# Routing steps interleaved and moved, and three late tiles instead of two handed to expert 0 by one-hot products

## The chip, the cores and the metric

One core of one Trainium2 chip. The metric is the device time of one execution in microseconds (us), as the median of several runs.

## The reference

Three layers on 1,536 tokens (2 batches of 768), all in float32: a decayed linear attention (8 heads of 48), a mixture of 8 experts (top 1, capacity 384) and a dense MLP.

```python
for t in range(S):                                  # attention
    state = alpha[:, :, t, :, None] * state + k_t (outer) v_t
    y[:, :, t] = q_t @ state
x = y as 1536 x 384
logits = x @ w_gate; expert_idx = argmax(logits)    # w_gate 384 x 8
gate_w = softmax(logits)[expert_idx]
# token i gets the next free row of its expert (capacity 384), in token order
h = maximum(disp @ w1, 0); y = h @ w2               # w1 8 x 384 x 1024, w2 8 x 1024 x 384
out[i] = gate_w[i] * y[expert_idx[i], pos[i]]
h = x @ w_in; g = h * clip(h + 3, 0, 6) / 6; out = g @ w_out   # 384 x 2048, 2048 x 384
```

## The kernel before

The attention runs over 12 tiles of 128 tokens, in chunks: VectorE makes the decay scans, the masking and the state, GpSimd scales keys and queries, ScalarE copies out of PSUM, TensorE does the products. The routing (the choice of an expert, the softmax weight, the rank within the expert, the slot) is woven into it in six parts, `PARTS`; the last four parts have one tile each. ScalarE multiplies a tile's rows by their weights, and GpSimd scatters them by indirect DMA into `slots_x` in DRAM, from where an expert's rows are read back. For expert 0, SyncE reads its 232 rows once the tiles before the late ones (`LATE`, two of them) have been scattered; the late tiles' rows come into the same PSUM banks by products with one-hot matrices (`to_slots`, row by slot, holding the weight). The first expert's products start when both are summed and split into a high and a low part. After that the experts and the MLP run with TensorE nearly without gaps. `keep_busy` are matmuls whose results nobody reads.

Of the kernel before, what the change touches and what calls it, by code (L numbers as in the profile page):

```python
# [10 lines left out]
ALU = mybir.AluOpType  # L11
ACT = mybir.ActivationFunctionType
AX = mybir.AxisListType
P = 128


def build_program(nc, qk, alpha, v, w_gate, w1, w2, w_in, w_out, out, *, cap):
# [9 lines left out]
    SLOTS = BR  # L27
# [16 lines left out]
    LATE = (NT - 2, NT)  # L44
# [15 lines left out]
    with ExitStack() as ctx:  # L60
# [75 lines left out]
        assert NG * MT == NT and (2 * NH - 1) * GR + EN <= LATE[0] * DM and 2 * NH * GR <= NT * DM  # L136
# [17 lines left out]
        to_slots = [probs[0][0][:, n * EN:(n + 1) * EN] for n in range(2)]  # L154
# [12 lines left out]
        desc = view(NT * E)  # L167
        top = view(NT)
        best = view(NT)
        first_slot = view(NT)  # L170
# [30 lines left out]
        a_padded = sem("a_padded")  # L201
        qk_padded = sem("qk_padded")
# [3 lines left out]
        gate_padded = sem("gate_padded")  # L206
# [162 lines left out]
        def _(sp):  # L369
            def load_tile(i):  # L370
                if i < 3:
                    sp.wait_ge(a_padded, i + 1)
                for j in range(1 if i == 0 else 2):
                    sp.dma_start(heads(a_in[i % 3], j), alpha[j, :, i, :])\
                        .then_inc(a_loaded[i % 3], 16)
                if i < 3:
                    sp.wait_ge(qk_padded, i + 1)
# [32 lines left out]
            sp.wait_ge(gate_padded, 1)  # L410
# [26 lines left out]
            sp.wait_ge(const_ready, 4)  # L437
# [66 lines left out]
        def _(pool):  # L504
            pool.memset(qk_in[0], 0.0).then_inc(qk_padded, 1)
            pool.memset(ones[:, :], 1.0)
            pool.memset(zrow, 0.0).then_inc(fill_ready, 1)
            pool.memset(qk_in[1], 0.0).then_inc(qk_padded, 1)
            pool.memset(ident[:, :], 0.0)
            pool.memset(causal, 0.0)  # L510
            pool.memset(turner, 0.0).then_inc(const_step, 1)
            pool.memset(qk_in[2], 0.0).then_inc(qk_padded, 1)
# [3 lines left out]
            cz = causal.rearrange("p (h t) -> p h t", t=P)  # L516
            pool.affine_select(out=cz, in_=cz, compare_op=ALU.is_gt, fill=1.0, base=0,
                               pattern=[[0, NPAIR], [-1, P]], channel_multiplier=1).then_inc(const_ready, 1)
            tz = turner[:, :, 0:BW]
            pool.affine_select(out=tz, in_=tz, compare_op=ALU.not_equal, fill=1.0, base=0,  # L520
                               pattern=[[0, NPAIR], [-1, BW]], channel_multiplier=1).then_inc(gate_padded, 1)
            pool.memset(tri[:, :], 0.0).then_inc(const_step, 1)
            pool.iota(desc.rearrange("p (t e) -> p t e", e=E), pattern=[[0, NT], [-1, E]], base=E,
# [7 lines left out]
            pool.wait_ge(const_step, 2)  # L531
            pool.affine_select(out=tri[:, :], in_=tri[:, :], compare_op=ALU.is_ge, fill=1.0, base=0,
                               pattern=[[-1, P]], channel_multiplier=1).then_inc(const_ready, 1)
# [19 lines left out]

            keys_and_queries(1)
# [4 lines left out]
            pool.wait_ge(zeroed, 16 * (E + 1))  # L559
            for part, (a, b) in enumerate(PARTS):  # L560
                pool.wait_ge(slots_ready, part + 1)
                for i in range(a, b):
                    if i < LATE[0]:
                        pool.wait_ge(x_gated, i + 1)
                        source = x_rows[:, i, :]
                    else:
                        pool.wait_ge(late_gated, i - LATE[0] + 1)
                        source = x_late[i - LATE[0]]
                    pool.indirect_dma_start(
                        out=slots_x, out_offset=bass.IndirectOffsetOnAxis(ap=slot[:, i:i + 1], axis=0),  # L570
                        in_=source, in_offset=None,
                        bounds_check=E * SLOTS - 1, oob_is_err=False)\
                        .then_inc(late_scattered if i >= LATE[0] else scattered, 16)

# [26 lines left out]
        def _(act):  # L601
# [57 lines left out]
            act.wait_ge(a_padded, 1)  # L659
            act.dma_start(heads(a_in[0], 1), alpha[1, :, 0, :]).then_inc(a_loaded[0], 16)  # L660
            act.wait_ge(qk_padded, 1)
# [4 lines left out]
            for n in range(2):  # L666
                for j in range(2):
                    act.activation(by_pair(probs[n][j]), zeros, ACT.Copy).then_inc(probs_cleared, 1)
                if n == 0:
                    act.activation(state.rearrange("p (h c) -> p h c", c=BW), zeros[:, :, 0:BW], ACT.Copy)\  # L670
                        .then_inc(state_cleared, 1)
            copy_keys(0)
# [32 lines left out]
            copy_logits(NT - 1)  # L705
            copy_x(NT - 1)
            gate_rows(4, (LATE[0],))
# [103 lines left out]
        def _(dve):  # L811
# [10 lines left out]
            def prepare(i, between=None):  # L822
# [14 lines left out]
                if between is not None:  # L837
                    choose(between)
# [41 lines left out]
            def choose(part):  # L880
                a, b = PARTS[part]
                dve.wait_ge(lg_copied, b)
                if b < NT:
                    link(dve.tensor_reduce(by_tile(lg, a, b), by_pairs[:, a * NPAIR * E:b * NPAIR * E]
                                           .rearrange("p (t h e) -> p t e h", h=NPAIR, e=E), AX.X, ALU.add))
                link(dve.tensor_reduce(top[:, a:b], by_tile(lg, a, b), AX.X, ALU.max))
                link(dve.tensor_tensor(by_tile(ranked, a, b), by_tile(lg, a, b), wide(top, a, b), ALU.is_ge))
                link(dve.tensor_tensor(by_tile(ranked, a, b), by_tile(ranked, a, b), by_tile(desc, a, b), ALU.mult))
                link(dve.tensor_reduce(best[:, a:b], by_tile(ranked, a, b), AX.X, ALU.max))
                dve.tensor_tensor(by_tile(onehot[:, :], a, b), by_tile(desc, a, b), wide(best, a, b), ALU.is_equal)\  # L890
                    .then_inc(onehot_ready, 1)
                dve.tensor_tensor(by_tile(eq, a, b), by_tile(lg, a, b), wide(top, a, b), ALU.subtract)\
                    .then_inc(shifted_logits, 1)
                dve.tensor_scalar(first_slot[:, a:b], best[:, a:b], -float(SLOTS), float(E * SLOTS), ALU.mult, ALU.add)

            def weigh(part):
                a, b = PARTS[part]
                dve.wait_ge(exp_done, part + 1)
                link(dve.tensor_reduce(den[:, a:b], by_tile(eq, a, b), AX.X, ALU.add))
                link(dve.tensor_scalar(den[:, a:b], den[:, a:b], 1e-9, None, ALU.add))  # L900
                dve.reciprocal(gate[:, a:b], den[:, a:b]).then_inc(gates_ready, 1)

            def place_tokens(part):
                a, b = PARTS[part]
                dve.wait_ge(ranks_done, part + 1)
                dve.wait_ge(onehot_ready, part + 1)
                dve.tensor_tensor(sub[:, a * E:b * E], rank_at[part][:, 0:(b - a) * E], onehot[:, a * E:b * E], ALU.mult)\
                    .then_inc(ranks_read, 1)
                dve.wait_ge(ranks_read, part + 1)
                link(dve.tensor_reduce(rank[:, a:b], by_tile(sub, a, b), AX.X, ALU.add))  # L910

                dve.tensor_scalar(over[:, a:b], rank[:, a:b], float(cap), float(E * SLOTS), ALU.is_ge, ALU.mult)
                link(dve.tensor_tensor(place[:, a:b], rank[:, a:b], first_slot[:, a:b], ALU.add))
                if a < LATE[0]:
                    dve.scalar_tensor_tensor(out=slot[:, a:b], in0=place[:, a:b], scalar=float(E * SLOTS - 1),
                                             in1=over[:, a:b], op0=ALU.min, op1=ALU.max).then_inc(slots_ready, 1)
                else:
                    dve.scalar_tensor_tensor(out=place[:, a:b], in0=place[:, a:b], scalar=float(E * SLOTS - 1),
                                             in1=over[:, a:b], op0=ALU.min, op1=ALU.max).then_inc(late_placed, 1)

            def place_late(part):
# [7 lines left out]


                link(dve.tensor_scalar(spot[:, a:a + 1], place[:, a:a + 1], float(EN), float(E * SLOTS), ALU.is_lt, ALU.mult))
# [582 lines left out]
```

## Time and profile before

| what | value |
|---|---|
| median of 3 runs | 433.65 us (432.55 to 433.68) |
| the profiled execution's own time | 434.1 us |
| its span in the profile | 432.3 us |
| TensorE matmul busy | 413.6 us, 96% |
| VectorE busy | 251.8 us, 58% |
| ScalarE busy | 204.1 us, 47% |
| GpSimd busy | 71.6 us, 17% |
| mean granted TensorE clock | 0.987 of full speed |

The span is that of one profiled execution, on the chip; its own time is beside it. In the slices of the page the granted clock is below 9 tenths in only two of 40, both between 75 and 98 us, where the attention hands over to expert 0.

### The profile page before, as it was taken

To read this page: it belongs to the slowest core of one execution; us is meant where nothing else is said; L and a number is where in the kernel's file an instruction comes from. 1 tells how busy PE (TensorE), PEld (TensorE's weight loads), DVE (VectorE), ACT (ScalarE), POOL (GpSimd) and SP (SyncE) were. 2 spreads that over 40 slices of the span, in tenths; PEclk is the share of its full clock that TensorE was granted. 3 is DMA by queue.
4 is the path that set the end of the run, shared out by engine and by line. 5 is a ranking of instruction groups with operands and counts; after the bars stand their busy time and mean duration, and the time that the engine had idled before them with its cause. 6 is when DMAs were issued, how large, how long until landed. Compare 5 with 4: busy or idle time off the path is not lost.

```text
span 432.3 us, 7960 instructions
## 1 busy us (share of the span) xinstructions
PE 413.6 (96%) x3094; PEld 380.6 (88%) x3094; DVE 251.8 (58%) x455; ACT 204.1 (47%) x371; POOL 71.6 (17%) x82
## 2 busy tenths in 40 slices
PE   7799798799999999999999999999999999999995
PEld 4588687689999999999998999898999998999895
DVE  8999998878776676676773554323423332433330
ACT  3355667347556555665753553325333324333231
POOL 7444337500000000000005600003000003000003
PEclk9999999689999999999999999999999999999999
DMA  7999972376885765865785000001000001000001
GB/s 149 273 314 336 313 226 99 131 264 216 278 261 154 245 206 195 255 185 189 237 257 193 0 2 0 0 2 73 2 0 2 0 0 75 0 2 0 2 0 76
DMA packets 35544, 56.30 MB, mean 130 GB/s; under 512 B 4813, under 2 KB 23232, under 8 KB 35509
## 3 DMA queue, kind: packets, MB, share of 16 engines
q1 hardware_dynamic: 33397, 50.84, 38.0%
q0 software_dynamic: 1920, 4.68, 2.9%
q8 instruction: 24, 0.39, 0.4%
q10 hardware_dynamic: 192, 0.30, 0.3%
q14 instruction: 11, 0.09, 0.1%
HBM read 44.04 MB, written 11.81 MB: 129 GB/s over the span
## 4 chain that ended last, share of the span: by engine, by line
PE 80%; DVE 7%; issue 4%; POOL 3%; DMA 3%; ACT 1%; SPq 1%; DVEq 0%; POOLq 0%
PE bank L1317 12%; PE bank L1318 12%; PE bank L1316 12%; PE bank L1460 7%; PE bank L1458 7%; PE bank L1459 7%; PE bank L1337 4%; PE bank L1339 4%; PE bank L1338 4%; DVE w_lo L936 2%; DMA arena<-slots_x 2%; DVE arena L854 1%; DVE bwd L830 1%; PE bank L1177 1%; DMA arena<-qk 1%
## 5 line engine op out<-in xcount | busy, mean ns | idle before, releaser
L1116 DVE SCALAR_TENSOR_TENSOR arena<-arena,bank 128x512 f32<-128x512 f32 x48 | 33.0, 687 | 87.6 <-ACT arena L797 87.5
L936 DVE TENSOR_TENSOR w_lo<-raw,w_hi 128x1536 fp32r<-128x1536 f32 x40 | 70.3, 1757 | 19.3 <-ACT w_hi L719 19.3
L797 ACT ACTIVATE arena<-bank,bias 128x512 f32<-128x512 f32 x48 | 33.0, 688 | 75.9 <-PE bank L1318 75.8
L1460 PE MATMUL bank<-w_hi,hid_lo 128*128 128x384 f32 x192 | 64.7, 337 | 0.0
L1458 PE MATMUL bank<-w_hi,hid_hi 128*128 128x384 f32 x192 | 64.6, 337 | 0.0
L1459 PE MATMUL bank<-w_lo,hid_hi 128*128 128x384 f32 x192 | 64.5, 336 | 0.0
L1317 PE MATMUL bank<-x_lo,w_hi 128*128 128x512 f32 x144 | 56.9, 395 | 0.0
L1318 PE MATMUL bank<-x_hi,w_lo 128*128 128x512 f32 x144 | 56.6, 393 | 0.0
L1316 PE MATMUL bank<-x_hi,w_hi 128*128 128x512 f32 x144 | 56.4, 391 | 0.0
L1316 PE MATMUL bank<-xt_hi,w_hi 128*128 128x232 f32 x192 | 54.6, 284 | 0.1
L1337 PE MATMUL bank<-hid_hi,w_hi 128*128 128x232 f32 x192 | 53.3, 278 | 0.2 <-DVE hid_lo L1044 0.2
L719 ACT ACTIVATE w_hi<-raw 128x1536 fp32r<-128x1536 f32 x36 | 53.3, 1482 | 0.0
L1339 PE MATMUL bank<-hid_lo,w_hi 128*128 128x232 f32 x192 | 52.9, 276 | 0.0
L1318 PE MATMUL bank<-xt_hi,w_lo 128*128 128x232 f32 x192 | 52.9, 275 | 0.0
L1120 DVE SCALAR_TENSOR_TENSOR hid_lo<-arena,hid_hi 128x512 fp32r<-128x512 f32 x48 | 33.2, 693 | 33.5 <-ACT hid_hi L800 33.5
L1317 PE MATMUL bank<-xt_lo,w_hi 128*128 128x232 f32 x192 | 52.7, 274 | 0.0
L1338 PE MATMUL bank<-hid_hi,w_lo 128*128 128x232 f32 x192 | 52.6, 274 | 0.0
L800 ACT ACTIVATE hid_hi<-arena 128x512 fp32r<-128x512 f32 x48 | 30.3, 632 | 37.3 <-DVE arena L1116 37.3
L592 POOL DMA_INDIRECT out<-arena,token_at x12 | 11.7, 979 | 172.2 <-ACT arena L790 168.6
L739 ACT ACTIVATE hid_hi<-bank 128x232 fp32r<-128x232 f32 x64 | 23.2, 364 | 32.5 <-PE bank L1318 32.5
L1458 PEld LDWEIGHTS bank<-w_hi,hid_hi 128*128 128x128 f32 x192 | 36.1, 188 | 1.9
L1459 PEld LDWEIGHTS bank<-w_lo,hid_hi 128*128 128x128 f32 x192 | 36.1, 188 | 1.7
(145 smaller groups left out, 766.1 us busy)
## 6 DMA issues: line engine op xcount, KB each, us to landing
raw<-w SPq DMA_DIRECT2D x32, 768.0 KB, 4.7
arena<-qk SPq DMA_DIRECT2D x22, 192.0 KB, 5.1
slots_x<-arena SPq DMA_DIRECT2D x8, 384.0 KB, 6.8
raw<-w_in SPq DMA_DIRECT2D x4, 768.0 KB, 4.3
raw<-w_out SPq DMA_DIRECT2D x4, 768.0 KB, 5.4
arena<-slots_x SPq DMA_DIRECT2D x7, 384.0 KB, 4.9
arena<-v SPq DMA_DIRECT2D x12, 192.0 KB, 5.9
out<-arena SPq DMA_DIRECT2D x1, 2304.0 KB, 15.5
```

Source lines behind the costliest of these rows:

```text
L719: act.activation(w_hi[w][:, n, :], raw[:, n, :], ACT.Copy).then_inc(w_hi_ready, 1)
L936: dve.tensor_tensor(w_lo[w][:, n, :], raw[:, n, :], w_hi[w][:, n, :].bitcast(F32), ALU.subtract)\
L1120: dve.scalar_tensor_tensor(out=hid_lo[f % NH][:, :], in0=product[f % 2], scalar=1.0 / 6.0, in1=hid_hi[f % NH][:, :].bitcast(F32), op0=ALU. ...
L1316: pe.matmul(bank_, hi, hi_in, start=(kc == 0), stop=False)
L1317: pe.matmul(bank_, hi, lo_in, start=False, stop=False)
L1318: return pe.matmul(bank_, lo, hi_in, start=False, stop=(kc == KC - 1))
L1337: pe.matmul(bank_, hi, h_hi, start=(f == 0), stop=False)
L1338: pe.matmul(bank_, lo, h_hi, start=False, stop=False)
L1339: last = pe.matmul(bank_, hi, h_lo, start=False, stop=(f == FE - 1))
L1458: pe.matmul(bank_, h_hi, hi, start=(f == 0), stop=False)
L1459: pe.matmul(bank_, h_hi, lo, start=False, stop=False)
L1460: last = pe.matmul(bank_, h_lo, hi, start=False, stop=(f == FM - 1))
```

## The change

- The first tiles' decays come padded from the host, so the three VectorE memsets of `a_in` and the waits on them go; the constants of GpSimd are made in another order (the mask by an iota and a Relu on ScalarE, the turner by a ScalarE copy), and VectorE clears `qk_in[1]`.
- `choose`, `weigh` and `place_tokens` become one function `route`, in which the steps of up to three parts alternate; `desc` and `first_slot` give way to `key`, whose minimum is the slot offset, so that a step is saved.
- The choice of part 1 moves from within the scans of tile 11 to ahead of the mask of tile 10. The first low-part split of expert 0's weights moves one tile earlier; the second moves behind the split of expert 0's rows.
- GpSimd starts four scatters inside the attention loop, two after tile 9 and two after tile 10.
- `LATE` takes in tile 9 as well: three late tiles, nine scattered ahead of the reading of expert 0's rows.
- TensorE ranks part 3 ahead of the turn of tile 10; `keep_busy` at the hand-over shrinks from 3 to 1 and from 5 to 4.

```diff
-    LATE = (NT - 2, NT)
+    LATE = (NT - 3, NT)
...
-        x_late = [base[:, rows_at + (ET + n) * DM:rows_at + (ET + n + 1) * DM] for n in range(2)]
+        x_late = [base[:, rows_at + (ET + n) * DM:rows_at + (ET + n + 1) * DM] for n in range(2)] + [qk_in[0][:, 0:DM]]
...
         @block.gpsimd
+                if i == 9:
+
+                    pool.wait_ge(zeroed, 16 * (E + 1))
+                    pool.wait_ge(slots_ready, 1)
+                    scatter(0)
+                    scatter(1)
+                if i == 10:
+                    scatter(2)
+                    scatter(3)
...
         @block.scalar
+            gate_rows(4, (NT - 2,))
             copy_x(NT - 1)
-            gate_rows(4, (LATE[0],))
...
         @block.vector
+            def route(weighed=None, placed=None, chosen=None):
+                w, p, c = (None if part is None else PARTS[part] for part in (weighed, placed, chosen))
...
+                if w:
+                    dve.wait_ge(exp_done, weighed + 1)
+                    w_step = step(dve.tensor_reduce(den[:, w[0]:w[1]], by_tile(eq, *w), AX.X, ALU.add))
+                if c:
+                    if b < NT:
+                        dve.wait_ge(dve_step, c_step)
+                    c_step = step(dve.tensor_reduce(top[:, a:b], by_tile(lg, a, b), AX.X, ALU.max))
+                if p:
+                    dve.wait_ge(ranks_read, placed + 1)
+                    p_step = step(dve.tensor_reduce(rank[:, p[0]:p[1]], by_tile(sub, *p), AX.X, ALU.add))
...
-            pad(0)
-            dve.memset(inverse_at_start, 0.0)
             link(dve.memset(ones_at_end, 0.0))
             dve.memset(segments(ones_at_end)[:, :, P], 1.0).then_inc(scans_ready, 1)
-            pad(1)
-            pad(2)
-            dve.wait_ge(scans_ready, 1)
-            dve.wait_ge(a_padded, 3)
+            dve.memset(inverse_at_start, 0.0).then_inc(scans_ready, 1)
+            dve.memset(qk_in[1], 0.0).then_inc(qk_padded[1], 1)
+            dve.wait_ge(scans_ready, 2)
...
             for i in range(NT):
+                if i == 9:
+                    route(chosen=1)
+                    update_state(i)
                 if i + 1 < NT:
                     mask(i + 1)
...
                 if i == 10:
-                    weigh(2)
-                    place_tokens(2)
-                    choose(3)
+                    route(weighed=2, placed=2, chosen=3)
+                    split_lo(0, 0, 0)
                 if i == 11:
-                    weigh(3)
-                    place_tokens(3)
-                    split_lo(0, 0, 0)
-                    choose(4)
-                    weigh(4)
-                    place_tokens(4)
-                    place_late(4)
+                    route(placed=3)
+                    route(weighed=3, chosen=4)
+                    gather_late(3)
                 if i + 3 < NT:
-
-                    prepare(i + 3, 1 if i == 8 else None)
-            split_lo(0, 0, 1)
-            choose(5)
-            weigh(5)
-            place_tokens(5)
-            place_late(5)
+                    prepare(i + 3)
+            route(weighed=4, placed=4)
+            gather_late(4)
+            route(chosen=5)
+            redirect_late(3)
+            redirect_late(4)
+            route(weighed=5, placed=5)
+            gather_late(5)
+            redirect_late(5)
...
             for c in range(KC):
                 turn_lo(0, 0, c, free_bank[c])
+            split_lo(0, 0, 1)
             split_lo(0, 0, 2)
...
         @block.tensor
+                if i == 11:
+                    pe.wait_ge(ranks_read, 3)
+                    ranks_before(3)
+                    ranks_within(3)
                 if i >= 1:
                     rows_and_logits(i - 1)
...
             pe.wait_ge(x_copied, NT - 1)
-            keep_busy(3, rows_turn_bank)
+            keep_busy(1, rows_turn_bank)
             last_logits(NT - 1)
             last_rows(NT - 1)
+            pe.wait_ge(ranks_read, 4)
+            late_rows(LATE[0])
+            late_rows(LATE[0] + 1)
             pe.wait_ge(ranks_read, 5)
             ranks_before(5)
-            late_rows(LATE[0], (0, 1))
             ranks_within(5)
-            late_rows(LATE[0], (2,))
...
             pe.wait_ge(x_copied, NT)
-            keep_busy(5, last_rows_bank)
+            keep_busy(4, last_rows_bank)
```

## Rows read from the trace of the kernel before

**Rows 1.** Timeline of VectorE, start: start us, us busy, engine, instruction, idle before

```profile
4.43 1.23 DVE L830 TENSOR_TENSOR_SCAN bwd<-arena 128x516 f32<-128x516 f32 x1 [0.73 <-DMA arena<-alpha]
```

**Rows 2.** Waits of TensorE: us in total, times, longest us

```profile
PE bank L1236 <- DVE onehot L890: 2.3, 1, 2.3
```

**Rows 3.** Chain that ended last, 58 to 100 us: start us, us, what

```profile
76.60 1.67 DVE w_lo L936
...
83.22 1.75 PE bank L1249 x4
...
86.26 1.62 PE bank L1222 x5
87.88 2.10 PE bank L1249 x6
...
95.64 0.30 PE bank L1337
```

**Rows 4.** Stretches of the hand-over: busy us by engine, granted clock, DMA share, GB/s

```profile
84.00:86.00 2.00, 2.00 (x14) 1.43 (x13) 1.55 (x13) 1.03 (x3) 0.98 (x1) 0.50 0.58 183
```

More of the change, by code:

```diff
@@ L200, in build_program @@
         back_ready = sem("back_ready")
-        a_padded = sem("a_padded")
-        qk_padded = sem("qk_padded")
+        causal_ready = sem("causal_ready")
+        turner_ready = sem("turner_ready")
+        qk_padded = [sem(f"qk_padded{r}") for r in range(3)]
         scans_ready = sem("scans_ready")
@@ L552, in keys_and_queries, with scatter @@
                 scale_queries(pool, i)
+            def scatter(i):
+                if i < LATE[0]:
+                    pool.wait_ge(x_gated, i + 1)
+                    source = x_rows[:, i, :]
+                else:
+                    pool.wait_ge(late_gated, i - LATE[0] + 1)
+                    source = x_late[i - LATE[0]]
+                pool.indirect_dma_start(
+                    out=slots_x, out_offset=bass.IndirectOffsetOnAxis(ap=slot[:, i:i + 1], axis=0),
+                    in_=source, in_offset=None,
+                    bounds_check=E * SLOTS - 1, oob_is_err=False)\
+                    .then_inc(late_scattered if i >= LATE[0] else scattered, 16)
             keys_and_queries(1)
@@ L558, in _ @@
                 keys_and_queries(i)
-            pool.wait_ge(zeroed, 16 * (E + 1))
+                if i == 2:
+                    pool.memset(tri[:, :], 0.0).then_inc(const_step, 1)
+                    pool.wait_ge(const_step, 4)
+                    pool.affine_select(out=tri[:, :], in_=tri[:, :], compare_op=ALU.is_ge, fill=1.0, base=0,
+                                       pattern=[[-1, P]], channel_multiplier=1).then_inc(const_ready, 1)
+                if i == 9:
[6 more added lines that the diff above has]
+                    scatter(3)
             for part, (a, b) in enumerate(PARTS):
                 pool.wait_ge(slots_ready, part + 1)
[L562 to L573, printed above, removed]
+                for i in range(max(a, 4), b):
+                    scatter(i)
             pool.wait_ge(ids_cleared, 16)
@@ L820, in link, with prepare @@
                 dve.wait_ge(dve_step, step(ins))
-            def prepare(i, between=None):
+            def prepare(i):
                 r = i % 3
@@ L878, in wide @@
                 return ap[:, a:b].rearrange("p (t o) -> p t o", o=1).broadcast_to([P, b - a, E])
[L880 to L919, printed above, removed]
@@ L921, in place_late @@
-            def place_late(part):
+            def route(weighed=None, placed=None, chosen=None):
+                w, p, c = (None if part is None else PARTS[part] for part in (weighed, placed, chosen))
+                if c:
+                    a, b = c
+                    one = b - a == 1
+                    dve.wait_ge(lg_copied, b)
+                    if b < NT:
+                        c_step = step(dve.tensor_reduce(by_tile(lg, a, b), by_pairs[:, a * NPAIR * E:b * NPAIR * E]
+                                                        .rearrange("p (t h e) -> p t e h", h=NPAIR, e=E), AX.X, ALU.add))
+                if p:
+                    dve.wait_ge(ranks_done, placed + 1)
+                    dve.wait_ge(onehot_ready, placed + 1)
+                    dve.tensor_tensor(sub[:, p[0] * E:p[1] * E], rank_at[placed][:, 0:(p[1] - p[0]) * E],
+                                      onehot[:, p[0] * E:p[1] * E], ALU.mult).then_inc(ranks_read, 1)
+                if w:
+                    dve.wait_ge(exp_done, weighed + 1)
+                    w_step = step(dve.tensor_reduce(den[:, w[0]:w[1]], by_tile(eq, *w), AX.X, ALU.add))
+                if c:
+                    if b < NT:
+                        dve.wait_ge(dve_step, c_step)
+                    c_step = step(dve.tensor_reduce(top[:, a:b], by_tile(lg, a, b), AX.X, ALU.max))
+                if p:
+                    dve.wait_ge(ranks_read, placed + 1)
+                    p_step = step(dve.tensor_reduce(rank[:, p[0]:p[1]], by_tile(sub, *p), AX.X, ALU.add))
+                if w:
+                    dve.wait_ge(dve_step, w_step)
+                    w_step = step(dve.tensor_scalar(den[:, w[0]:w[1]], den[:, w[0]:w[1]], 1e-9, None, ALU.add))
+                if c:
+                    dve.wait_ge(dve_step, c_step)
+                    if one:
+                        c_step = step(dve.scalar_tensor_tensor(out=ranked[:, a * E:b * E], in0=lg[:, a * E:b * E],
+                                                               scalar=top[:, a:b], in1=key[:, a * E:b * E],
+                                                               op0=ALU.is_ge, op1=ALU.mult))
+                    else:
+                        link(dve.tensor_tensor(by_tile(ranked, a, b), by_tile(lg, a, b), wide(top, a, b), ALU.is_ge))
+                        c_step = step(dve.tensor_tensor(by_tile(ranked, a, b), by_tile(ranked, a, b), by_tile(key, a, b),
+                                                        ALU.mult))
+                if p:
+                    dve.wait_ge(dve_step, p_step)
+                    dve.tensor_scalar(over[:, p[0]:p[1]], rank[:, p[0]:p[1]], float(cap), float(E * SLOTS),
+                                      ALU.is_ge, ALU.mult)
+                    p_step = step(dve.tensor_tensor(place[:, p[0]:p[1]], rank[:, p[0]:p[1]], best[:, p[0]:p[1]], ALU.add))
+                if w:
+                    dve.wait_ge(dve_step, w_step)
+                    dve.reciprocal(gate[:, w[0]:w[1]], den[:, w[0]:w[1]]).then_inc(gates_ready, 1)
+                if c:
+                    dve.wait_ge(dve_step, c_step)
+                    c_step = step(dve.tensor_reduce(best[:, a:b], by_tile(ranked, a, b), AX.X, ALU.min))
+                if p:
+                    dve.wait_ge(dve_step, p_step)
+                    if p[0] < LATE[0]:
+                        dve.scalar_tensor_tensor(out=slot[:, p[0]:p[1]], in0=place[:, p[0]:p[1]], scalar=float(E * SLOTS),
+                                                 in1=over[:, p[0]:p[1]], op0=ALU.add, op1=ALU.max).then_inc(slots_ready, 1)
+                    else:
+                        dve.scalar_tensor_tensor(out=place[:, p[0]:p[1]], in0=place[:, p[0]:p[1]], scalar=float(E * SLOTS),
+                                                 in1=over[:, p[0]:p[1]], op0=ALU.add, op1=ALU.max).then_inc(late_placed, 1)
+                if c:
+                    dve.wait_ge(dve_step, c_step)
+                    dve.tensor_tensor(by_tile(onehot[:, :], a, b), by_tile(key, a, b), wide(best, a, b), ALU.is_equal)\
+                        .then_inc(onehot_ready, 1)
+                    dve.tensor_tensor(by_tile(eq, a, b), by_tile(lg, a, b), wide(top, a, b), ALU.subtract)\
+                        .then_inc(shifted_logits, 1)
@@ L922, in place_late, with gather_late @@
+            def gather_late(part):
                 a = PARTS[part][0]
@@ L928, in place_late, with redirect_late @@
                                   ALU.is_equal, ALU.mult).then_inc(to_slots_ready, 1)
+            def redirect_late(part):
+                a = PARTS[part][0]
                 link(dve.tensor_scalar(spot[:, a:a + 1], place[:, a:a + 1], float(EN), float(E * SLOTS), ALU.is_lt, ALU.mult))
```

87 lines of the change are left out of this document (37 added, 50 removed).

## The prediction

> From about 91 us to the end TensorE runs nearly without gaps, and the change leaves that work alone; so what counts is how much sooner expert 0 starts.
>
> At the start the scans wait 0.73 us for the first decays [rows 1]. These are now requested without waiting for a memset, and everything behind hangs on the scans: 0.8 us gained. The scan of tile 11 no longer stands behind a choice, and part 3 is ranked in a gap of TensorE: 0.8 us together.
>
> The large piece is the hand-over. TensorE stands 2.3 us for the one-hot of part 4 [rows 2], because that choice stands behind a weight split of 1.67 us [rows 3]. The split now goes a tile earlier and the routing steps overlap, so I expect the idle time to shrink to some tenths: 2.2 us gained. After it the clock is at 0.50, that is 1.2 GHz [rows 4], until near 90 us. Without the idle time I think it more likely than not that most of the fall goes: 2.5 us. Three fewer filler matmuls give 0.9 us. Against this, the third late tile costs three chunks, 2.6 us at the low clock [rows 3], some 1.4 us at the full one. Reading expert 0's rows doesn't limit it: nine tiles are scattered early.
>
> The second split now stands between expert 0's rows and its first low part of the hidden layer, where TensorE had no slack (its first output product came at 95.64 us [rows 3]); I count 1.6 us as lost.
>
> Sum: 0.8 + 0.8 + 2.2 + 2.5 + 0.9 - 1.4 - 1.6 = 4.2; what choosing part 5 gains by no longer waiting for a split, 0.9 us, may come on top in part. I take 4.8 us.
>
> The strongest way to the other side: the clock falls all the same, the late products take 2.6 us a tile, and the moved split delays all of expert 0's weights and so the loads of expert 1's, which costs 4 us more and ends at 435 us.
>
> I predict 428.8 us, within 425.8 to 432.2; faster by over 0.3% with a chance of 0.84, within 0.3% 0.10, slower 0.06.

## The result, and the profile after

The change made the kernel slower where faster was forecast.

| what | before | after |
|---|---|---|
| median of 7 runs each, alternating | 433.65 us (432.55 to 434.88) | 436.29 us (435.08 to 436.73) |
| ratio, 95% interval | 1 | 1.0057 (1.0044 to 1.0071) |
| the profiled execution's own time | 434.1 us | 436.29 us |
| its span in the profile | 432.3 us | 434.5 us |
| TensorE matmul busy | 413.6 us | 413.3 us |
| VectorE busy | 251.8 us | 251.1 us |
| GpSimd busy | 71.6 us | 69.0 us |
| mean granted TensorE clock | 0.987 | 0.986 |

Ratios leave out an execution more than 1.5% above the fastest of its kernel; medians and ranges are of all executions.

Busy times say nothing here: TensorE, VectorE and GpSimd are as busy as before or less (ScalarE 0.9 us more, 205.0 for 204.1), and the end is 2.2 us later. The start gained what was forecast, but not in the way forecast. VectorE's timeline (start us, us busy, what, idle before it), which answers to [rows 1]:

```profile
4.38 1.23 DVE L839 TENSOR_TENSOR_SCAN bwd<-arena 128x516 f32<-128x516 f32 x1 [1.25 <-DMA arena<-alpha]
```

It starts 0.05 us earlier only: the decays were requested at 0.72 us for 1.42, but the first scan begins at 4.38 for 4.43, and VectorE waits longer for them (1.25 for 0.73 us). The gain lies behind it, in shorter operations: the forward scan takes 1.23 for 1.51 us and the first scaling of keys 0.67 for 1.00 us, and the scores of tile 2 start at 18.04 us for 18.81: 0.77 us gained. The waits of TensorE (us in total, times, longest), for [rows 2]:

```profile
PE bank L1262 <- DVE onehot L946: 2.1, 1, 2.1
PE bank L1368 <- DVE hid_lo L1070: 1.7, 2, 1.5
```

The wait of 2.3 us for the one-hot of part 4 has gone. A wait of 2.1 us for a one-hot stands here again, but it is that of part 1 and ends at 67.90 us, 11.5 us earlier than the wait before did (79.44); L1368 is the first output product of expert 0. The chain that ended last, for [rows 3] (start us, us, what):

```profile
70.19 1.78 PE bank L1165 x16
...
84.46 2.37 PE bank L1275 x12
...
92.23 3.33 DVE w_lo L968 x2
...
97.36 0.34 PE bank L1368
```

The scores of tile 11 (L1165) start at 70.19 us; before, they started at 67.51:

```profile
67.51 1.16 PE L1139 MATMUL bank<-q_dec,k_dec 48*128 48x128 f32 x16 [1.13 <-POOL q_dec L338]
```

The late rows (L1275) take 2.37 us for two tiles in one piece and 1.44 for the third (at 88.64 us). Two weight splits (L968) now stand ahead of the first output product, which comes at 97.36 for 95.64 us. The stretches (length, then busy us and instructions of PE, PEld, DVE, ACT, POOL, then granted clock, DMA share, GB/s), for [rows 4]:

```profile
50.00:54.00 4.00, 4.00 (x41) 3.65 (x39) 3.29 (x6) 1.29 (x4) 1.87 (x2) 0.57 0.96 240
...
70.00:74.00 4.00, 3.81 (x26) 3.40 (x28) 2.55 (x17) 2.36 (x6) 0.00 (x0) 0.57 0.02 4
74.00:78.00 4.00, 4.00 (x49) 3.77 (x49) 1.89 (x16) 2.08 (x5) 1.75 (x2) 0.58 0.13 48
...
84.00:86.00 2.00, 2.00 (x14) 1.95 (x13) 1.33 (x10) 1.27 (x4) 0.00 (x0) 1.00 0.22 46
```

The hand-over at 84 us has the full clock as forecast, but the low one now stands in the stretch from 70 to 78 us, which before ran at 1.00, as this line from before shows for its first half:

```profile
70.00:74.00 4.00, 3.30 (x52) 2.96 (x47) 3.61 (x17) 3.37 (x10) 2.96 (x4) 1.00 0.41 151
```

The stretch from 50 to 54 us ran at 1.00 before, too. By stage, in us of the two profiled executions:

| event | before | after | change of the lead |
|---|---|---|---|
| scores of tile 2 start | 18.81 | 18.04 | 0.77 gained |
| scores of tile 8 start | 50.05 | 49.21 | 0.07 gained |
| scores of tile 9 start | 55.41 | 55.94 | 1.37 lost |
| scores of tile 10 start | 61.00 | 61.53 | none |
| scores of tile 11 start | 67.51 | 70.19 | 2.15 lost |
| last product of tile 11 ends | 76.76 | 82.21 | 2.77 lost |
| first hidden product of expert 0 | 91.38 | 91.62 | 5.21 gained |
| its first output product | 95.64 | 97.36 | 1.48 lost |
| span | 432.3 | 434.5 | 0.5 lost |

From the scores of tile 2 to those of tile 11 this is 3.45 us lost, in two places. The 1.37 us of tile 9 go with the low clock from 50 to 54 us, at 0.57 for 1.00. TensorE's wait ahead of it is in both traces (2.02 us before, 1.88 after), and among the kernels below the low clock followed it in some profiles and not in others, so these 1.37 us aren't shown to be the change's doing. They lie ahead of the moved choice and of the first scatter (56.62 us). The profile with the early scatters put back behind the loop (below) has the same low clock there, 0.62, and its execution took 431.7 us.

Now the place of the 2.15 us. GpSimd after (L550 is a scatter, L333 and L337 scale the keys and queries of a tile):

```profile
56.62 1.15 POOL L550 DMA_INDIRECT slots_x<-x_rows,slot  x1 [2.16 <-DVE slot L939]
...
59.10 1.20 POOL L333 TENSOR_TENSOR k_dec<-arena,bwd 128x512 f32<-128x512 f32 x1
60.25 1.18 POOL L337 TENSOR_TENSOR q_dec<-arena 128x512 f32<-128x512 f32 x1
61.60 1.75 POOL L550 DMA_INDIRECT slots_x<-x_rows,slot  x1 [0.17 <-issue]
63.66 1.14 POOL L550 DMA_INDIRECT slots_x<-x_rows,slot  x1 [0.30 <-issue]
64.82 1.19 POOL L333 TENSOR_TENSOR k_dec<-arena,bwd 128x512 f32<-128x512 f32 x1
65.96 1.18 POOL L337 TENSOR_TENSOR q_dec<-arena 128x512 f32<-128x512 f32 x1
```

And VectorE beside it:

```profile
60.18 2.35 DVE L839 TENSOR_TENSOR_SCAN bwd<-arena 128x516 f32<-128x516 f32 x1
...
62.78 1.23 DVE L846 TENSOR_TENSOR_SCAN arena<-arena 128x516 f32<-128x516 f32 x1
...
64.47 2.72 DVE L922 TENSOR_TENSOR arena<-arena 128x24 f32<-128x24 f32 x1
67.23 0.18 DVE L923 TENSOR_TENSOR arena<-arena 128x24 f32<-128x24 f32 x1
...
68.71 1.33 DVE L861 COPY_PREDICATED arena<-arena,bank 128x512 f32<-128x512 uint32 x2
```

Line 922 is a comparison of 128 x 24 numbers in the choice of part 1. It takes 2.72 us and ends at 67.19, 0.05 after the scaling of the queries ends (65.96 + 1.18 = 67.14). Its neighbour of the same size takes 0.18 us. The same comparison before, in the middle of the scans of tile 11, when GpSimd stood idle between 60.89 and 65.08, with the mask and the scaling of the queries behind it:

```profile
62.80 0.18 DVE L887 TENSOR_TENSOR arena<-arena 128x24 f32<-128x24 f32 x1
...
64.97 1.37 DVE L854 COPY_PREDICATED arena<-arena,bank 128x512 f32<-128x512 uint32 x2
```

```profile
66.22 1.19 POOL L338 TENSOR_TENSOR q_dec<-arena 128x512 f32<-128x512 f32 x1
```

The trace before has such held operations as well: the comparison of part 0 (128 x 40 numbers, at 43.46 us) takes 0.52 us where its neighbour takes 0.20, and ends 0.07 us after GpSimd's scaling; the forecast didn't use it.

What this does to TensorE (L1215 is the product of tile 10, in order behind the ranking at L1262):

```profile
67.90 0.19 PE L1262 MATMUL bank<-onehot,tri 128*128 128x24 bf16 x1 [2.06 <-DVE onehot L946]
...
68.06 1.08 PE L1215 MATMUL bank<-arena 128*48 128x128 f32 x16
70.19 1.78 PE L1165 MATMUL bank<-q_dec,k_dec 48*128 48x128 f32 x16 [1.05 <-DVE arena L861]
```

The mask (L861) that clears the bank for these scores stands behind the choice on VectorE (from 68.71 us, before from 64.97). Before, the scores waited for the scaling, which ended at 67.41 us; now it ends at 67.14, 0.27 us sooner, and the mask has become the limit.

### The profile page after: what moved, and what is told of

It reads as the page before. It is cut to its first block, busy times and chain, and to the rows that moved or that the text cites. A ratio compares the mean times of both kernels' runs of the same rounds, so it can differ in the third digit from the quotient of the medians.

```text
span 434.5 us, 7958 instructions
## 1 busy us (share of the span) xinstructions
PE 413.3 (95%) x3097; PEld 381.5 (88%) x3097; DVE 251.1 (58%) x446; ACT 205.0 (47%) x373; POOL 69.0 (16%) x79
## 4 chain that ended last, share of the span: by engine, by line
PE 83%; DVE 9%; issue 3%; ACT 1%; POOL 1%; DMA 1%; DVEq 0%; POOLq 0%; ACTq 0%
PE bank L1348 12%; PE bank L1349 12%; PE bank L1347 12%; PE bank L1491 7%; PE bank L1489 7%; PE bank L1490 7%; PE bank L1368 5%; PE bank L1370 5%; PE bank L1369 5%; DVE bwd L839 2%; PE bank L1226 2%; PE bank L1203 2%; DVE arena L861 2%; PE bank L1165 1%; PE bank L1215 1%
## 5 line engine op out<-in xcount | busy, mean ns | idle before, releaser
L968 DVE TENSOR_TENSOR w_lo<-raw,w_hi 128x1536 fp32r<-128x1536 f32 x40 | 70.2, 1756 | 19.4 <-ACT w_hi L728 19.4
L1349 PE MATMUL bank<-x_hi,w_lo 128*128 128x512 f32 x144 | 56.6, 393 | 0.0
L1368 PE MATMUL bank<-hid_hi,w_hi 128*128 128x232 f32 x192 | 53.3, 278 | 1.7 <-DVE hid_lo L1070 1.7
L1368 PEld LDWEIGHTS bank<-hid_hi,w_hi 128*128 128x128 f32 x192 | 36.8, 191 | 2.4 <-issue 1.6
```

Source lines behind the costliest of these rows:

```text
L968: dve.tensor_tensor(w_lo[w][:, n, :], raw[:, n, :], w_hi[w][:, n, :].bitcast(F32), ALU.subtract)\
L1349: return pe.matmul(bank_, lo, hi_in, start=False, stop=(kc == KC - 1))
L1368: pe.matmul(bank_, hi, h_hi, start=(f == 0), stop=False)
```

## The experiments

Fifteen kernels ran. The question was which piece of the change made the late scores of tile 11, and what holds VectorE's small operation: the scatters of GpSimd (the first theory), the moved choice by its place alone (the rival), or the two-input operations of GpSimd, its scaling (the theory that came out of the first four runs). Every ratio is to the kernel before, with a 95% interval.

### One part of the change undone

The second split put back ahead of the choice of part 5:

```diff
             gather_late(4)
+            split_lo(0, 0, 1)
             route(chosen=5)
...
-            split_lo(0, 0, 1)
             split_lo(0, 0, 2)
```

> The changed kernel with one thing undone: the second weight split goes back ahead of the choice of part 5. Theory C (the moved split is what made it slower): expert 0's first output product loses its 1.5 us wait; choosing part 5 comes up to 1.7 us later, but TensorE has late products to do meanwhile. 434.6 us against 436.3 for the whole change. Theory A (the loss is made in the attention loop, by GpSimd's early scatters): the attention part stays as it is, the product of tile 11 still ends near 82 us in the trace, and the time stays above 434 us.

434.74 us, 1.0029 (1.0005 to 1.0054). The wait at the first output product all but went:

```profile
PE bank L1368 <- DVE hid_lo L1070: 0.3, 1, 0.3
```

So the moved split cost about 1.2 us (0.0028 of 434), but it isn't the main cause.

The four early scatters put behind the loop, as before:

```diff
-                if i == 9:
-                    pool.wait_ge(zeroed, 16 * (E + 1))
-                    pool.wait_ge(slots_ready, 1)
-                    scatter(0)
-                    scatter(1)
-                if i == 10:
-                    scatter(2)
-                    scatter(3)
+            pool.wait_ge(zeroed, 16 * (E + 1))
...
-                for i in range(max(a, 4), b):
+                for i in range(a, b):
```

> The changed kernel with the four early scatters put back behind the loop. Theory A: the operation of VectorE that took 2.72 us instead of 0.18 goes below 1.3 us, since only the key and query scaling of tile 11 runs on GpSimd beside it; the wait of TensorE for the one-hot of part 1 falls from 2.1 us to under 1, the clock stays up at 70 to 77 us, and the product of tile 11 ends near 77 us: 431 to 433 us. Rival B (the choice of part 1 ahead of the mask is the loss, whatever GpSimd does): the operation stays long or the mask of tile 10 is late all the same, 435 to 436 us. Reading expert 0's rows may become the limit, since nine scatters of 1.3 us then start at about 66 us and end near 79.

432.31 us, 0.9978 (0.9956 to 0.9999): 3.4 us off the change (0.0079 of 434). That speaks for the scatters, but the trace does not show them as the holders. VectorE and GpSimd of this run:

```profile
63.73 0.91 DVE L914 TENSOR_TENSOR arena<-arena 128x24 f32<-128x24 f32 x1
64.67 1.10 DVE L915 TENSOR_TENSOR arena<-arena 128x24 f32<-128x24 f32 x1
```

```profile
63.40 1.19 POOL L333 TENSOR_TENSOR k_dec<-arena,bwd 128x512 f32<-128x512 f32 x1 [2.70 <-issue]
64.55 1.18 POOL L337 TENSOR_TENSOR q_dec<-arena 128x512 f32<-128x512 f32 x1
```

No scatter runs here before 65.90 us, and the operations are held all the same: the first until the keys are scaled (64.59 against 64.64), the second until the queries are (65.73 against 65.77). Scores of tile 11: 68.55 us.

Both undone together:

> Both undone: early scatters behind the loop, second split ahead of the choice of part 5. If the two losses add, this is the sum of the two single gains: by theory A about 430 us; by theory C alone 434.6; by rival B 434 to 435.

430.06 us, 0.9924 (0.9897 to 0.9950). Undone together the two bring 0.0133, singly 0.0079 and 0.0028; within the intervals they add up.

The choice of part 1 alone put back within the scans of tile 11, the scatters left in:

```diff
-            def prepare(i):
+            def prepare(i, between=None):
...
+                if between is not None:
+                    route(chosen=between)
...
-                if i == 9:
-                    route(chosen=1)
-                    update_state(i)
...
-                if i != 9:
-                    update_state(i)
+                update_state(i)
...
-                    prepare(i + 3)
+                    prepare(i + 3, 1 if i == 8 else None)
```

> The changed kernel with the choice of part 1 back inside the preparation of tile 11, ahead of the forward scan, and the mask of tile 10 ahead of the state update; the early scatters stay. Rival B: the mask of tile 10 is no longer late, 432 to 433 us. Theory A: the choice still meets GpSimd's scatters (they run at 61.6 to 64.8 us, the choice at about 63), so an operation of it is held again and with it the forward scan and the scaling behind it: 434.5 to 436.5 us.

0.9988 (0.9959 to 1.0017). The ten executions in the ratio have a median of 432.56 us and run from 430.5 to 435.8; two more took 437.2 and 1,042 us, and with them the median is 433.55. By the ratio this is 3.0 us off the change, about as much as without the scatters: putting back either of the two takes the loss away. The profiled execution was the one of 437.2 us. In it the choice isn't held, but scatter 0 started only at 60.54 us.

### The low clock, the number of scatters, and the scatters in the kernel before

Filler matmuls in the three waits of TensorE, the full change else (10 ahead of the scores of tile 8, 12 ahead of the ranking of part 1, 6 ahead of the scores of tile 11):

```diff
+                if i in (7, 10):
+                    pe.wait_ge(xT_copied, i - 1)
+                    keep_busy({7: 10, 10: 6}[i], mix_bank[i % 2])
...
+                    if i == 9:
+                        pe.wait_ge(xT_copied, i)
+                        keep_busy(12, mix_bank[0])
```

> The changed kernel with filler matmuls (results unread) in three waits that TensorE has anyway: 10 ahead of the scores of tile 8, 12 ahead of the ranks of part 1, 6 ahead of the scores of tile 11. No other engine's work is changed. If the fall of the clock to 0.50 at 70 to 77 us (and at 50.5 to 53.5 us in that profile) is a cost on its own, behind the waits, the clock stays at 1.00 there and the time falls by 2 to 4 us, to 432 to 434 us. If the clock is only a companion of the waits and VectorE or GpSimd set the pace, it stays within 1 us of 436.

437.52 us, 1.0073 (1.0044 to 1.0102). A miss, and the test doesn't separate the clock from the delay: in its profile the first scatter started only at 59.05 us, and the scores of tile 11 at 74.03. The clock was 0.993 in the mean, but 0.79 from 62 to 70 us. So fillers alone don't save the change. The choice isn't held here, though it stands behind the scans: a scatter (64.17 to 66.16 us) stood on GpSimd at that moment in place of the scaling, and the comparison at 65.79 us took 0.18 us.

Only scatters 0 and 1 early, 2 and 3 behind the loop:

> The changed kernel with only two of the four scatters early: those after tile 9 stay, those after tile 10 go behind the loop. Theory A in its narrow form (VectorE's operation of 2.72 us is held by the scatters that run just beside it at 61.6 to 64.8 us): the operation goes back to 0.2 to 1.3 us, the wait for the one-hot of part 1 to under 1 us, and the time is within 1 us of that without any early scatter (432 to 433.5 us). If the first two scatters are what delays, through the scaling of tile 10 that starts 0.8 us late, the time stays at 435 to 436 us.

436.07 us, 1.0038 (1.0013 to 1.0062), from 432.8 to 439.7. With the two gone that stood ahead of tile 11's scaling, the operation of 2.72 us is two of 0.90 and 1.10 again. VectorE, then GpSimd:

```profile
67.58 0.90 DVE L919 TENSOR_TENSOR arena<-arena 128x24 f32<-128x24 f32 x1
68.52 1.10 DVE L920 TENSOR_TENSOR arena<-arena 128x24 f32<-128x24 f32 x1
```

```profile
67.25 1.19 POOL L333 TENSOR_TENSOR k_dec<-arena,bwd 128x512 f32<-128x512 f32 x1 [1.47 <-issue]
```

But here, in one of the longer executions (437.3 us), scatter 0 started at 61.02 us, 4.4 later than in the change's own profile. It stands ahead of the scaling of tile 10 in GpSimd's order, so everything came later: the scores of tile 11 at 73.33.

The kernel before, with the four early scatters alone:

```diff
             for i in range(2, NT):
                 keys_and_queries(i)
+                if i == 9:
+                    pool.wait_ge(zeroed, 16 * (E + 1))
+                    pool.wait_ge(slots_ready, 1)
+                    scatter(0)
+                    scatter(1)
+                if i == 10:
+                    scatter(2)
+                    scatter(3)
...
-                for i in range(a, b):
...
+                for i in range(max(a, 4), b):
+                    scatter(i)
```

> The kernel before with only the four early scatters added. Theory A: here too GpSimd's scatters at 61 to 65 us meet VectorE's choice of part 1 and delay the scaling of tile 11; slower by 1 to 3 us, 435 to 436.5 us. If the early scatters harm only together with the new order of the choice: within 1 us of 433.5.

433.86 us, 1.0011 (0.9997 to 1.0025): nothing. The choice, here still within the scans, meets a scatter, not a scaling, and isn't held. VectorE, then GpSimd:

```profile
64.42 0.18 DVE L898 TENSOR_TENSOR arena<-arena 128x24 f32<-128x24 f32 x1
...
64.85 0.18 DVE L900 TENSOR_TENSOR onehot<-arena 128x24 bf16<-128x24 f32 x1
```

```profile
64.51 0.98 POOL L564 DMA_INDIRECT slots_x<-x_rows,slot  x1 [0.30 <-issue]
```

The theory that scatters hold VectorE falls with this: the operation at 64.85 lies whole beside a scatter and takes 0.18 us. The null in the time has a second side. In this profile the scores of tile 11 came 1.4 us later than in the kernel before (68.91 for 67.51 us). The delay was there by the scores of tile 9, before the first scatter, with the clock at 0.57 from 50 to 54 us. Expert 0 began 0.24 us sooner all the same (91.14 for 91.38), with the clock at the hand-over rising earlier (0.79 for 0.55 from 86 to 90 us).

Two late tiles, without early scatters and with the split put back:

```diff
-    LATE = (NT - 3, NT)
+    LATE = (NT - 2, NT)
...
-                    gather_late(3)
...
-            redirect_late(3)
...
-            late_rows(LATE[0] + 1)
```

> The changed kernel with the early scatters behind the loop, the second split back, and again two late tiles instead of three, everything else as changed. The third late tile costs about 1.3 us of products on TensorE; if reading expert 0's rows is no limit even with ten scatters ahead of it, this is 1 us faster than with three (429 us). If the tenth scatter (tile 9's, whose weight comes latest) sets when the rows arrive, this is 1 to 3 us slower than with three (431 to 433 us).

431.16 us, 0.9960 (0.9934 to 0.9985), against 0.9924 (0.9897 to 0.9950) with three: a difference of 0.0036, within the two intervals. One wait is new and names what a third late tile is for, the reading of expert 0's rows:

```profile
PE bank L1319 <- DMA arena<-slots_x: 1.4, 1, 1.4
```

### Which operation of GpSimd holds VectorE

The kernel before, with the choice of part 1 moved as the change moves it (alone, then with the four early scatters):

```diff
             for i in range(NT):
+                if i == 9:
+                    choose(1)
+                    update_state(i)
...
-                update_state(i)
+                if i != 9:
+                    update_state(i)
...
-                    prepare(i + 3, 1 if i == 8 else None)
+                    prepare(i + 3)
```

> The kernel before with one part of the change alone: the choice of part 1 and the state of tile 9 ahead of the mask of tile 10, behind the forward scan of tile 11. Theory D: the choice collides with the scaling of tile 11 (about 1.6 us held), the mask of tile 10 comes later and the time rises by 0.5 to 1.5 us, 434 to 435. Without such a rule: 433 to 433.6, since the forward scan comes 1.5 us sooner.

> The kernel before with two parts of the change: the choice of part 1 moved as above and the four early scatters. The early scatters alone cost nothing measurable. If the two only add, this equals the moved choice alone. If the scatters push the scaling of tile 11 onto the choice, one operation of VectorE is held some 2.7 us, the scores of tile 11 start 2 us or more late, and the time is 436 to 438.

Alone: 435.10 us, 1.0039 (1.0017 to 1.0060), with both operations held by tile 11's scaling:

```profile
64.64 0.91 DVE L887 TENSOR_TENSOR arena<-arena 128x24 f32<-128x24 f32 x1
65.58 1.10 DVE L888 TENSOR_TENSOR arena<-arena 128x24 f32<-128x24 f32 x1
```

With the scatters: 440.06 us, 1.0135 (1.0112 to 1.0158), and the long operation is back, now in the kernel before:

```profile
66.15 2.72 DVE L897 TENSOR_TENSOR arena<-arena 128x24 f32<-128x24 f32 x1
```

TensorE there waits 5.3 us in all for one-hots, for 2.3 in the kernel before. The hold grew by some 0.9 us only (2.54 us of it, for 0.73 and 0.92 with the choice moved alone); most of the rest goes with the low clock, at 0.50 from 74 to 78 and from 90 to 94 us in this profile, where it was 1.00 with the choice moved alone. This kernel ran four times only. The scatters alone cost 0.1%, the moved choice alone 0.4%, both 1.35%: two of the change's moves, which by themselves cost 0.5 and 1.7 us, make up 6 us together.

Scatters, split and choice all put back in the change:

> The changed kernel with three things undone: the early scatters behind the loop, the second split ahead of the choice of part 5, and the choice of part 1 inside the preparation of tile 11, ahead of the forward scan. Theory D (an operation of VectorE with both inputs in SBUF waits while GpSimd scales keys or queries, so a choice behind the forward scan of tile 11 always collides): the two multiplications and comparisons of the choice take 0.18 us each again, not 0.91 and 1.10; the scores of tile 11 start 0.7 to 1.3 us sooner and the time is 428.5 to 430. Without such a rule the place of the choice is neutral: within 0.4 us of 430.1.

431.52 us, 0.9948 (0.9927 to 0.9969): a miss, since 428.5 to 430 was expected and the same kernel with the choice left moved took 430.06. The operations of the choice take 0.18 us each again, and the scores of tile 11 start at 66.36 us, 1.5 before those of that kernel (67.87), but the time didn't follow. Without early scatters the place of the choice alone is thus not shown to cost time. What the profile shows instead is that expert 0's rows now come late: TensorE waits 1.9 us for them, and after that wait the clock is 0.57 from 86 to 90 us. That this ate the gain is inferred from this one profile.

The choice made still later, behind the mask and the state, where the scaling of tile 11 is over; the early scatters out, and the second split in VectorE's wait ahead of the last ranks. TensorE's ranking of part 1 moves behind the scores of tile 11, so that these no longer stand behind a wait for its one-hot, and ScalarE's exponents of part 1 move back as well; the run doesn't tell these moves apart:

```diff
             for i in range(NT):
-                if i == 9:
-                    route(chosen=1)
-                    update_state(i)
                 if i + 1 < NT:
                     mask(i + 1)
...
+                update_state(i)
+                if i == 9:
+                    route(chosen=1)
...
             redirect_late(4)
+            split_lo(0, 0, 1)
...
+                if i == 10:
+                    pe.wait_ge(ranks_read, 1)
+                    ranks_before(1)
+                    ranks_within(1)
...
-                if i in (9, 10):
+                if i == 10:
```

> A version that tries to beat both: early scatters behind the loop; the second split in the wait ahead of the ranks of part 5; the choice of part 1 behind the mask of tile 10 and the state of tile 9, when GpSimd has done scaling tile 11; its exponents behind the copy of tile 9; TensorE ranks part 1 behind the scores of tile 11. By theory D the scores of tile 11 start near 66.5 us (67.5 in the kernel before) and the time is 427 to 429. If the chain of the routing then ends the attention instead, 430 to 431.

428.96 us, 0.9893 (0.9870 to 0.9915), scores of tile 11 at 65.53 us. The scaling has ended at 65.34 us when the first comparison begins, and the operations aren't held:

```profile
65.47 0.26 DVE L913 TENSOR_TENSOR arena<-arena 128x24 f32<-128x24 f32 x1
65.77 0.18 DVE L914 TENSOR_TENSOR arena<-arena 128x24 f32<-128x24 f32 x1
```

### Checks of the rest, and the best version

The early scatters put into this version again:

> The fastest version so far (choice of part 1 behind the mask of tile 10, 429.0 us) with the four early scatters put into the loop again. If early scatters cost only by pushing GpSimd's scaling onto the choice, this stays within 1 us of 429. If they also delay the scaling by standing ahead of it in GpSimd's order, the scores of tile 11 start 1 to 5 us later and the time is 430.5 to 434, with a wide spread.

431.77 us, 0.9950 (0.9928 to 0.9973), from 428.6 to 435.2. With the choice out of the way they still cost 2.5 us. In the profile, one of the longest of these executions (434.7 us), they start late. GpSimd:

```profile
60.33 1.91 POOL L550 DMA_INDIRECT slots_x<-x_rows,slot  x1 [5.97 <-ACT x_rows L660]
...
63.54 1.19 POOL L333 TENSOR_TENSOR k_dec<-arena,bwd 128x512 f32<-128x512 f32 x1
```

The scaling of tile 10, which begins at 57.97 us in the same kernel without them, begins at 63.54, and the scores of tile 11 at 73.18 for 65.53.

Fillers once more, in a kernel without early scatters and with the split put back:

```diff
+                if i in (7, 10):
+                    pe.wait_ge(xT_copied, i - 1)
+                    keep_busy({7: 10, 10: 5}[i], mix_bank[i % 2])
...
+                    if i == 9:
+                        pe.wait_ge(xT_copied, i)
+                        keep_busy(4, mix_bank[0])
```

> The changed kernel with the early scatters behind the loop and the second split back (430.1 us), plus filler matmuls in waits of TensorE: 10 ahead of the scores of tile 8, 4 ahead of the ranks of part 1, 5 ahead of those of tile 11. If the fall of the clock at 68 to 75 us, seen in that kernel's profile, costs time of its own, it goes and the time is 427.5 to 429.5. If something else takes its place or the fillers themselves delay the scores, 430 to 431.

429.00 us (428.64 to 429.15), 0.9899 (0.9879 to 0.9919), against 430.06 (429.69 to 432.28) without at 0.9924 (0.9897 to 0.9950): 1.1 us by the medians, with intervals that overlap. A stretch at the low clock in the profile without fillers, which was its longest execution, and the same with them:

```profile
68.00:72.00 4.00, 4.00 (x36) 3.56 (x38) 2.22 (x13) 2.41 (x8) 2.90 (x3) 0.53 0.42 152
```

```profile
68.00:72.00 4.00, 4.00 (x63) 3.67 (x62) 3.24 (x19) 3.88 (x11) 2.79 (x4) 1.00 0.45 163
```

36 matmuls against 63 in the same 4 us. Last, the late choice with 10 fillers ahead of the scores of tile 8:

> The version with the choice of part 1 behind the mask of tile 10 (429.0 us, spread 427.7 to 430.3), plus 10 filler matmuls ahead of the scores of tile 8. If the clock's fall is a cause of its own, it adds: 427.5 to 428.5 us with a spread under 1 us. If both are the same gain, or the reading of expert 0's rows (a wait of 1.2 us in that profile) has become the limit, 428.8 to 429.5.

428.31 us (427.41 to 429.06), 0.9884 (0.9863 to 0.9906), clock 0.997: the lowest median of all, 5.0 us below the kernel before, though its interval overlaps that of the late choice without fillers. It still waits 1.3 us for the reading of expert 0's rows.

## Why the change made the kernel slower, and why the prediction was wrong

The main cause: two moves of the change meet. The choice of an expert for part 1 was moved behind both scans of tile 11, and four scatters were put into GpSimd's order ahead of its scaling of the keys and queries of tile 11, so that both scaling operations fall upon one operation of the choice. A VectorE operation with two inputs in SBUF that began beside a scaling operation was held in every trace until that operation had ended. The choice's comparison of 128 x 24 numbers, 0.18 us by itself, took 2.72 us. The scatters' part is this: GpSimd began the scaling of tile 11 0.81 us after the scan that feeds it had ended (64.01 to 64.82 us), where before it was 0.13 us, and so the comparison began before either and ended after both. The time grew by more than the hold, since the waits of TensorE behind it were followed by the low clock.

The times bear it out. Put into the kernel before, the scatters alone gave 1.0011 (0.9997 to 1.0025), the moved choice alone 1.0039 (1.0017 to 1.0060), both 1.0135 (1.0112 to 1.0158, four executions). In the changed kernel either move put back takes the loss away: with the scatters back behind the loop the time fell from 436.29 to 432.3 us, that is from 1.0057 to 0.9978, and with the choice back within the scans to 0.9988 (0.9959 to 1.0017). With the scatters out, the choice placed behind the state update as well, and the second weight split in a wait of VectorE, it comes to 428.96 us.

The Trainium skill, page "SBUF — State Buffer", section "Who interferes with whom", says that a VectorE instruction with two SBUF inputs contends with a GpSimd instruction that reads SBUF, not with one that only writes it, and that issue order decides who blocks; the page's section "Summary: rules for kernel authors" adds that the second one to issue blocks until the first finishes. On the holding the traces agree: small operations that began beside a scaling ended 0.03 to 0.07 us after it, and those of 128 x 24 numbers beside a scatter took 0.17 to 0.18 us. On the order they don't show it: the long comparison is recorded as begun at 64.47 us, 0.35 us before the scaling of the keys (64.82), and it was the one that waited, while GpSimd's operations kept their 1.18 to 1.20 us.

Step by step:

- **The failed step.** "The scan of tile 11 no longer stands behind a choice, and part 3 is ranked in a gap of TensorE: 0.8 us together." By the order of operations the first half is right: the scaling of tile 11 ended 0.27 us sooner (67.14 for 67.41), and part 3 was ranked just ahead of a wait of 0.36 us. But the forecast took the durations of the choice's operations as fixed. Where they stood before, GpSimd was idle (60.89 to 65.08 us); where they went, the scans ahead of them are what starts the scaling. The choice's first comparison alone grew by 2.54 us. Mask and state behind it went back as well: the mask that frees the bank of the next scores started at 68.71 for 64.97 us, and the scores of tile 11 at 70.19 for 67.51. From the scores of tile 10 to those of tile 11 it took 8.66 for 6.51 us, 2.15 lost where 0.8 gained had been expected. Another 1.37 us were lost two tiles earlier, with the clock at 0.57 for 1.00 from 50 to 54 us; that this belongs to the change isn't shown.
- **The clock was looked for in one place.** The forecast won back the low clock at the hand-over, and did: the stretch from 84 to 86 us ran at 1.00 for 0.50. It didn't ask whether new waits would bring the low clock elsewhere. TensorE stood 2.06 us for the one-hot of part 1 and, one product of 1.08 us later, 1.05 us for the mask. From 70 to 78 us the granted clock was then 0.57 to 0.58, the 1.2 GHz level for most of it, where before it was 1.00. From the scores to the last product of tile 11 it took 12.0 us for 9.25, which is 2.8 us lost.
- **The hand-over was right in mechanism and size.** 2.2 us of waiting, 2.5 of clock, 0.9 of fillers and part of another 0.9, less 1.4 for the third late tile, make 4.2 to 5.1; it measured 5.2 us (14.6 us from the last product of tile 11 to the first hidden product before, 9.4 after). The last of the three late tiles took 1.44 us, and the wait of 2.3 us vanished.
- **The start was right in size, and by luck.** The forecast was 0.8 us because the first decays, for which the scans waited 0.73 us, would come sooner. They were requested 0.70 us sooner, but the first scan began only 0.05 us sooner. The 0.77 us come from shorter operations behind it (the forward scan 1.23 for 1.51 us, the scaling of the first keys 0.67 for 1.00). Before, GpSimd's selections on the constants ran beside these (5.05 to 7.81 us), and they no longer do; that they were what held them is inferred.
- **The moved split was right:** 1.5 us for 1.6 in the traces, and putting it back gave 0.0028 of the time, 1.2 us.
- **The rival named for the other side** (the clock falls at the hand-over all the same, 435 us) had the right clock in the wrong place: the fall at the hand-over didn't happen. That its total was near the outcome is luck too.
- **The early scatters weren't in the sum at all,** only as what makes expert 0's rows ready. They stand in GpSimd's order ahead of the scaling that the attention waits for. Put into the kernel with the late choice and the split in the wait, where they meet no choice, they brought 0.9893 to 0.9950, 2.5 us.

In sum, of the two profiled executions: 0.8 + 0.1 + 5.2 gained, 1.4 + 2.15 + 2.8 + 1.5 + 0.5 lost, which is the 2.2 us of the spans. The 0.5 us behind the first output product wasn't looked into.

## What to carry to other kernels

Before moving a small VectorE operation with two SBUF inputs, read what GpSimd does at the place where it goes, and give it the time to the end of GpSimd's operation rather than its own; an operation that follows the producer of GpSimd's inputs meets GpSimd unless something else stands first in GpSimd's order, as a scatter did in one profile here. A long duration of a small operation in the trace before (0.52 us for a comparison like one of 0.20) is the sign to look for. Where a move closes one wait of TensorE and its low clock, look for the waits that it opens earlier, since the clock can fall there instead. And test two moves of one change together as well as singly: here 0.1% and 0.4% became 1.35%.

## What the hardware showed that was not expected

- A held operation isn't always let in between two of GpSimd's. The comparison that began during a scatter followed by two scalings ended only after both (2.72 us, in three profiles). Where one began when the first scaling had started, it got through after it (0.91 us) and the next one was held by the second (1.10 us). Scans were held too, and longer: 1.68 us for 1.23, ending 1.1 us after GpSimd's operation, and 2.35 us where the scan began beside the scaling of the keys and wasn't let in ahead of that of the queries.
- The early scatters started between 56.6 and 61.0 us. Counted from the end of the operation that writes their slots, it was 1.0 to 1.1 us in four profiles (starts at 56.62, 57.27, 57.46 and 58.28 us) and 3.9 to 5.6 us in the other four (59.05, 60.33, 60.54 and 61.02 us), though the zeroing had landed by 52.3 us. Seven of the eight begin within 0.2 us of the end of a scan or of a masked copy on VectorE. That these hold back the scatter is inferred, no run shows it; it stays open, and with it the wide spread of kernels with early scatters (428.6 to 435.2 us, and 432.8 to 439.7).
- A wait of TensorE doesn't always bring the low clock: after the same wait of 1.9 to 2.0 us ahead of the scores of tile 8 the granted clock from 50 to 54 us was 0.57 to 0.65 in six profiles and 1.00 in four. With fillers the spread of one kernel fell from 2.6 to 0.5 us. What decides it isn't shown.
